# Attention's memory and eight weight pieces moved down behind the first network's weights, x and g moved up

## The chip, the cores and the metric

One Trainium2 chip, one of its cores. The metric is the time of one execution on the device in microseconds (us), as the median of several runs. The core has five engines that run side by side and meet at semaphores: TensorE (PE in the profile, its weight loads PEld), VectorE (DVE), ScalarE (ACT), GpSimd (POOL) and SyncE (SP, which here only issues DMAs). All of them read and write one on-chip memory of 128 partitions; a tensor has the same bytes in each partition. TensorE writes its sums to a second memory, in banks of 512 float32 values.

## What is computed

Three stages, each fed by the one before, all in float32 at the interface.

```python
# attention: batch 4, 8 heads, 768 positions, head size 48
for t in range(S):
    cur = einsum('bhd,bhe->bhde', u[None] * k_t, v_t)
    y[:, :, t] = einsum('bhd,bhde->bhe', r_t, state + cur)
    state = w_t[..., None] * state + einsum('bhd,bhe->bhde', k_t, v_t)
x = y, as 3072 tokens x 384
# first network: 384 -> 2048 -> 384
h = x @ w_in;  x = (h * clip(h + 3, 0, 6) / 6) @ w_out
# second network: 384 -> 1536 -> 384
xn = x / sqrt(mean(x * x) + 1e-6) * rms_g
g = xn @ w_gate;  out = (g * sigmoid(g) * (xn @ w_val)) @ w_out
```

## The kernel before

The tokens go in six tiles of 512 (TT). Weights and activations of the two networks are each kept as two float32r numbers, a rounded high part and the rest, so a product takes three matmuls for every 128 rows: high x high, high x low, low x high (`into_hidden`, lines 1035 to 1037, through `product`; `out_of_hidden`, line 1051). One weight piece, 128 hidden units wide, thus takes nine matmuls of 512 columns. The weights are the stationary operand, loaded anew for each matmul; x (in `xs`) or the hidden values g (in `gs`) are the moving operand.

Attention runs in 24 groups of 128 positions. Its steps (MEET, PREP, INV1, INV2) are spread by hand (`cycles`, `half_a`) over the 16 pieces of each pass of the first network, `run1`, so its small matmuls (lines 1104 to 1157) stand between the large ones. There are seven such passes: the first two take half a tile each (256 columns), the others 512. The last pass has no attention any more, and in it ScalarE and VectorE split the second network's weights into two parts, from a ring of ten raw pieces (`raw`) that DMAs fill (lines 477 and 776). Then `tile2` runs six times, once for each tile of the second network: in step f (0 to 11) the gate piece f, the value piece f and, from f = 2 on, the output piece f - 2. Behind step 5, in all tiles but the last, two matmuls (lines 1218 and 1219) add up the squares for the next tile, with `ones` as the stationary and `sqr` as the moving operand.

Where a second-network piece lies is fixed by `slot_up` and `pieces2`:

```python
def slot_up(j):
    return w_x[:, j] if j < NX else w_up[:, j - NX]
```

j counts gate and value pieces in turn, 0 to 23, and NX is 8. So gate and value pieces of steps 0 to 3 lie in `w_x`, those of steps 4 to 11 in `w_up`, over the first network's first weights, and the output pieces in `w_dn`. `w_x` lies in memory that attention has left: attention's tensors are allocated between `attn_mem = ExitStack()` and `attn_mem.close()` (lines 93 to 123), and what is allocated behind the close takes their place.

The allocation, `sb` and `sa`, goes upwards from 0 in the order of the code. Worked out from the shapes, in bytes of a partition (starts are rounded up to 32):

| tensor | before | after |
|---|---|---|
| w_up (2 parts x 16 pieces) | 0 to 49,152 | 0 to 49,152 |
| w_dn | 49,152 to 98,304 | 49,152 to 98,304 |
| raw | 98,304 to 113,664 | 151,168 to 166,528 |
| xs | 113,664 to 138,240 | 166,528 to 191,104 |
| act_u, act_g | 138,240 to 146,432 | 191,104 to 199,296 |
| gs | 146,432 to 162,816 | 199,296 to 215,680 |
| xo | 162,816 to 168,960 | 215,680 to 221,824 |
| ones | 169,024 to 169,536 | 221,888 to 222,400 |
| attention's tensors | 169,536 to 222,400 | 98,304 to 151,168 |
| w_x (behind the close) | 169,536 to 194,112 | 98,304 to 122,880 |
| x2, ntmp, na | 194,112 to 208,448 | 122,880 to 137,216 |
| sqr | 208,448 to 212,544 | 137,216 to 141,312 |
| ny, nt | 212,544 to 216,640 | 141,312 to 145,408 |
| gap | none | 145,408 to 151,168 |

Of the kernel before, what the change touches and what calls it, by code (L numbers as in the profile page):

```python
# [25 lines left out]
F32R = mybir.dt.float32r  # L26
# [8 lines left out]
P = 128  # L35
C = 128
NCH = S // C
PAIRS = H // 2
TT = B * C
KT = DM // P  # L40
# [14 lines left out]
PLACED = 2  # L55
# [3 lines left out]
GRING = 4  # L59
FIRST_NORM = 1  # L60
SRING = 10
# [6 lines left out]
def build(nc, decT, rkT, valN, rkN, u, u_heads, w_in, w_out, w_gate, w_val, w_out2, rms_g, out, x2_dram):  # L68
    with ExitStack() as ctx:
        def sb(name, shape, dt=F32):  # L70
            return ctx.enter_context(nc.sbuf_tensor(name, shape, dt))
# [8 lines left out]
        raw_mem.close()  # L80
        w_up = sb("w_up", [P, NF1, 2, KT * P], F32R)
        w_dn = sb("w_dn", [P, NF1, 2, DM], F32R)
        raw = sb("raw", [P, SRING, KT * P])
        xs = sb("xs", [P, 2, 2, KT, TT], F32R)
        act_u = sb("act_u", [P, 2, TT])
        act_g = sb("act_g", [P, 2, TT])
        gs = sb("gs", [P, GRING, 2, TT], F32R)
        xo = sb("xo", [P, KT, TT])
        rms_s = sb("rms_s", [P, KT])
        half = sb("half", [P, 1])  # L90
        ones = sb("ones", [P, P], F32R)

        attn_mem = ExitStack()

        def sa(name, shape, dt=F32):
            return attn_mem.enter_context(nc.sbuf_tensor(name, shape, dt))
# [21 lines left out]
        val3 = sa("val3", [P, PLACED, 2, KT, HI2])  # L118
        u_h = sa("u_h", [P, PAIRS, 2])
        last = sa("last", [P, LASTS, PAIRS * PB])  # L120
        rk_t = [xo[:, g, :].rearrange("p (a t) -> p a t", a=PAIRS) for g in range(PLACED)]
        upper = att[:, 0, 0, 0:2, :].rearrange("p a t -> p (a t)")
        attn_mem.close()
        w_x = sb("w_x", [P, NX, 2, KT * P], F32R)
# [3 lines left out]
        sqr = sb("sqr", [P, 2, TT], F32R)  # L128
        ny = sb("ny", [P, TT])
        nt = sb("nt", [P, TT])  # L130

        ps_h = [ctx.enter_context(nc.psum_tensor(f"bank{i}", [P, 512], F32)) for i in range(2)]
        acc = ctx.enter_context(nc.psum_tensor("acc", [P, KT, 512], F32))
# [1194 lines left out]
```

## Time and profile before

| | us |
|---|---|
| median of 3 runs | 956.05 (953.65 to 956.09) |
| profiled execution | 953.81 |
| its span, first to last instruction | 952.1 |
| PE busy | 934.7 (98%) |
| DVE busy | 538.8 (57%) |
| ACT busy | 358.1 (38%) |
| POOL busy | 304.8 (32%) |

The profile is of one execution. Busy shares are of the span. A matmul's start is recorded, its end is modelled, so two matmuls that follow each other overlap in the record; how fast PE works is read from the distance between starts. The granted clock is the share of full speed that the chip allowed TensorE; its mean over the span is 0.996.

### The profile page before, as it was taken

The page shows a single profiled execution, that of the slowest core. Times are in us where ns is not written, and L with a number is a line of the kernel's source. Part 1 is how long each engine was busy: PE and PEld are TensorE (multiplying, and loading weights), DVE is VectorE, ACT ScalarE, POOL GpSimd, SP SyncE. Part 2 cuts the span into 40 slices and gives each one's busy share as a digit, 9 for nine tenths or more (in the row PEclk, how much of TensorE's full clock was granted, in tenths as well). Part 3 has the DMA queues.
Part 4 walks back from the last instruction along what each step waited for, and adds up shares of the span by engine and source line. Part 5 has one row for each costly group of instructions (what it writes and reads, how often), then busy time and mean ns, then how long its engine had stood idle before and what let it go on. Part 6 is the DMA issues. An engine that isn't in the chain of part 4 may idle for free.

```text
span 952.1 us, 17493 instructions
## 1 busy us (share of the span) xinstructions
PE 934.7 (98%) x7060; PEld 782.7 (82%) x7060; DVE 538.8 (57%) x781; ACT 358.1 (38%) x756; POOL 304.8 (32%) x246
## 2 busy tenths in 40 slices
PE   7899999999999999999999999999999999999998
PEld 7789988888888888888788888888888888888887
DVE  8897986667666676313784463463373373363332
ACT  4446544444444445435464123223223222313212
POOL 5687654455445454422561011011001101102000
PEclk9999999999999999999999999999999999999999
DMA  9855433223323222004222000010000001000000
GB/s 238 239 173 143 117 94 95 59 60 104 89 68 92 62 72 80 17 9 143 84 82 67 1 34 34 1 34 33 1 33 34 1 1 66 1 1 34 1 1 33
DMA packets 32927, 60.19 MB, mean 63 GB/s; under 512 B 6096, under 2 KB 19920, under 8 KB 32848
## 3 DMA queue, kind: packets, MB, share of 16 engines
q1 hardware_dynamic: 27392, 51.67, 18.9%
q10 hardware_dynamic: 5456, 7.41, 2.6%
q8 instruction: 56, 0.92, 0.4%
q14 instruction: 23, 0.19, 0.1%
HBM read 47.46 MB, written 9.44 MB: 60 GB/s over the span
## 4 chain that ended last, share of the span: by engine, by line
PE 88%; DVE 4%; ACT 3%; issue 2%; POOL 2%; DMA 1%; SPq 0%; ACTq 0%; DVEq 0%; POOLq 0%
PE acc L1051 32%; PE bank L1035 11%; PE bank L1037 11%; PE bank L1036 11%; PE pair L1036 5%; PE pair L1035 5%; PE pair L1037 5%; PE pair L1157 2%; DVE cum L682 1%; PE pair L1104 1%; PE acc L1247 1%; PE pair L1133 1%; PE bank L1125 1%; ACT att L501 1%; DVE ki L706 1%
## 5 line engine op out<-in xcount | busy, mean ns | idle before, releaser
L1051 PE MATMUL acc<-gs,w_dn 128*128 128x512 f32 (+1 forms) x1512 | 357.1, 382 | 0.7 <-POOL gs L928 0.7
L1051 PEld LDWEIGHTS acc<-gs,w_dn 128*128 128x128 f32 x1512 | 273.0, 188 | 55.0 <-POOL gs L928 0.9
L928 POOL TENSOR_TENSOR gs<-act_g,gs 128x512 fp32r<-128x512 f32 (+1 forms) x96 | 122.2, 1273 | 208.2 <-ACT gs L535 208.0
L1035 PE MATMUL bank<-xs,w_up 128*128 128x512 f32 (+1 forms) x480 | 180.1, 375 | 5.1 <-DMA xs<-y 1.4
L1037 PE MATMUL bank<-xs,w_up 128*128 128x512 f32 (+1 forms) x480 | 176.5, 368 | 0.0
L1036 PE MATMUL bank<-xs,w_up 128*128 128x512 f32 (+1 forms) x480 | 176.5, 368 | 0.0
L769 DVE SCALAR_TENSOR_TENSOR act_g<-act_u,bank 128x512 f32<-128x512 f32 (+1 forms) x112 | 68.0, 607 | 131.9 <-ACT act_u L527 131.0
L839 DVE TENSOR_TENSOR act_u<-act_u,bank 128x512 f32<-128x512 f32 x72 | 49.5, 687 | 149.2 <-ACT act_u L595 149.2
L527 ACT ACTIVATE act_u<-bank,half 128x512 f32<-128x512 f32 (+1 forms) x112 | 70.0, 625 | 137.9 <-PE bank L1037 137.8
L1035 PEld LDWEIGHTS bank<-xs,w_up 128*128 128x128 f32 x480 | 90.4, 188 | 23.2 <-DVE act_g L769 2.9
L599 ACT ACTIVATE gs<-act_g 128x512 fp32r<-128x512 f32 x72 | 45.5, 632 | 158.8 <-DVE act_g L845 158.8
L1036 PEld LDWEIGHTS bank<-xs,w_up 128*128 128x128 f32 x480 | 90.5, 188 | 15.4
L1037 PEld LDWEIGHTS bank<-xs,w_up 128*128 128x128 f32 x480 | 90.3, 188 | 15.2
L974 POOL TENSOR_TENSOR xs<-ntmp,xs 128x512 fp32r<-128x512 f32 x18 | 27.6, 1534 | 224.2 <-ACT xs L560 224.2
L595 ACT ACTIVATE act_u<-bank 128x512 f32<-128x512 f32 x72 | 43.0, 597 | 149.4 <-PE bank L1037 149.3
L535 ACT ACTIVATE gs<-act_g 128x512 fp32r<-128x512 f32 (+1 forms) x96 | 57.3, 596 | 84.1 <-DVE act_g L769 83.5
L699 DVE RECIPROCAL ki<-cum 112x128 f32<-112x128 f32 x96 | 83.8, 916 | 0.1
L845 DVE TENSOR_TENSOR act_g<-act_u,pair 128x512 f32<-128x512 f32 x72 | 49.5, 688 | 54.9 <-PE pair L1037 54.9
L849 DVE TENSOR_TENSOR gs<-act_g,gs 128x512 fp32r<-128x512 f32 x72 | 53.2, 738 | 36.9 <-ACT gs L599 36.3
L1035 PE MATMUL pair<-xs,w_up 128*128 128x512 f32 x144 | 56.0, 389 | 0.0
L1036 PE MATMUL pair<-xs,w_up 128*128 128x512 f32 x144 | 56.0, 389 | 0.0
L1037 PE MATMUL pair<-xs,w_up 128*128 128x512 f32 x144 | 56.0, 389 | 0.0
(119 smaller groups left out, 1152.4 us busy)
## 6 DMA issues: line engine op xcount, KB each, us to landing
rkt<-in_rkT SPq DMA_DIRECT2D x48, 192.0 KB, 3.7
rkn<-in_rkN SPq DMA_DIRECT2D x22, 384.0 KB, 4.2
val<-in_valN SPq DMA_DIRECT2D x22, 256.0 KB, 3.0
dec<-in_decT SPq DMA_DIRECT2D x48, 97.5 KB, 2.7
x<-x_dram SPq DMA_DIRECT2D x6, 768.0 KB, 4.3
x_dram<-xo SPq DMA_DIRECT2D x5, 768.0 KB, 4.1
out<-xo SPq DMA_DIRECT2D x5, 768.0 KB, 3.2
raw_dn<-in_w_out SPq DMA_DIRECT2D x14, 192.0 KB, 4.5
```

The lines of the kernel that those rows point to most:

```text
L527: act.activation(act_u[:, f % 2, tok], ps_h[f % 2][:, tok], ACT.Relu, scale=1.0 / 6.0, bias=half[:, 0:1]).then_inc(s_u, 1)
L535: act.activation(gs[:, f % GRING, 0, tok], act_g[:, f % 2, tok], ACT.Copy).then_inc(s_ghi, 1)
L699: dve.reciprocal(ki[0:DP, q, p, :, :], cum[0:DP, q, p, :, 1:T1]).then_inc(s_inv, 1)
L769: dve.scalar_tensor_tensor(out=g_of(e, f), in0=act_u[:, f % 2, tok], scalar=1.0, in1=ps_h[f % 2][:, tok], op0=ALU.min, op1=ALU.mult).then_ ...
L839: dve.tensor_tensor(act_u[:, f % 2, :], act_u[:, f % 2, :], ps_h[f % 2][:, :], ALU.mult).then_inc(s_silu, 1)
L845: dve.tensor_tensor(act_g[:, f % 2, :], act_u[:, f % 2, :], ps_v[f % 2][:, :], ALU.mult).then_inc(s_h, 1)
L849: dve.tensor_tensor(gs[:, f % GRING, 1, :], act_g[:, f % 2, :], gs[:, f % GRING, 0, :].bitcast(F32), ALU.subtract).then_inc(s_hlo, 1)
L928: pool.tensor_tensor(gs[:, f % GRING, 1, tok], act_g[:, f % 2, tok], gs[:, f % GRING, 0, tok].bitcast(F32), ALU.subtract).then_inc(s_glo, 1)
L1035: pe.matmul(dst, w_hi, x_hi, start=first, stop=False)
L1036: pe.matmul(dst, w_hi, x_lo, start=False, stop=False)
L1037: last = pe.matmul(dst, w_lo, x_hi, start=False, stop=end)
L1051: last = pe.matmul(ps_o[m][:, tok], w[:, wp, m * P:(m + 1) * P], gs[:, f % GRING, xp, tok], start=f == 0 and a == 0, stop=f == nf - 1 and ...
```

## The change

It allocates the same tensors in another order. Attention's memory begins right behind `w_dn`; `w_x` and what follows it take its place as before; a new tensor `gap` of 1440 floats, which nothing reads or writes, fills up to the end of attention's memory, so that what is allocated next doesn't lie on it; then come `raw`, `xs`, `act_u`, `act_g`, `gs`, `xo`, `rms_s`, `half` and `ones`, which lay below before. The instructions of every engine, their order and their waits are the same.

```diff
@@ -80,16 +80,6 @@
         raw_mem.close()
         w_up = sb("w_up", [P, NF1, 2, KT * P], F32R)
         w_dn = sb("w_dn", [P, NF1, 2, DM], F32R)
-        raw = sb("raw", [P, SRING, KT * P])
-        xs = sb("xs", [P, 2, 2, KT, TT], F32R)
-        act_u = sb("act_u", [P, 2, TT])
-        act_g = sb("act_g", [P, 2, TT])
-        gs = sb("gs", [P, GRING, 2, TT], F32R)
-        xo = sb("xo", [P, KT, TT])
-        rms_s = sb("rms_s", [P, KT])
-        half = sb("half", [P, 1])
-        ones = sb("ones", [P, P], F32R)
-
         attn_mem = ExitStack()
 
         def sa(name, shape, dt=F32):
@@ -118,7 +108,6 @@
         val3 = sa("val3", [P, PLACED, 2, KT, HI2])
         u_h = sa("u_h", [P, PAIRS, 2])
         last = sa("last", [P, LASTS, PAIRS * PB])
-        rk_t = [xo[:, g, :].rearrange("p (a t) -> p a t", a=PAIRS) for g in range(PLACED)]
         upper = att[:, 0, 0, 0:2, :].rearrange("p a t -> p (a t)")
         attn_mem.close()
         w_x = sb("w_x", [P, NX, 2, KT * P], F32R)
@@ -128,6 +117,18 @@
         sqr = sb("sqr", [P, 2, TT], F32R)
         ny = sb("ny", [P, TT])
         nt = sb("nt", [P, TT])
+        gap = sb("gap", [P, 1440])
+
+        raw = sb("raw", [P, SRING, KT * P])
+        xs = sb("xs", [P, 2, 2, KT, TT], F32R)
+        act_u = sb("act_u", [P, 2, TT])
+        act_g = sb("act_g", [P, 2, TT])
+        gs = sb("gs", [P, GRING, 2, TT], F32R)
+        xo = sb("xo", [P, KT, TT])
+        rms_s = sb("rms_s", [P, KT])
+        half = sb("half", [P, 1])
+        ones = sb("ones", [P, P], F32R)
+        rk_t = [xo[:, g, :].rearrange("p (a t) -> p a t", a=PAIRS) for g in range(PLACED)]
```

## Rows read from the trace of the kernel before

**Rows 1.** The page: busy us, share of the span, instructions; the chain of waits.

```profile
PE 934.7 (98%) x7060; PEld 782.7 (82%) x7060; DVE 538.8 (57%) x781; ACT 358.1 (38%) x756; POOL 304.8 (32%) x246
...
PE 88%; DVE 4%; ACT 3%; issue 2%; POOL 2%; DMA 1%; SPq 0%; ACTq 0%; DVEq 0%; POOLq 0%
```

**Rows 2.** Waits of PE, first and last of 13: us in total, times, longest.

```profile
PE acc L1247 <- DVE ones L858: 3.0, 1, 3.0
...
PE pair L1157 <- issue: 0.3, 1, 0.3
```

**Rows 3.** Timeline of PE at the third pass: start us, us, what, idle before.

```profile
124.98 0.47 PE L1035 MATMUL bank<-xs,w_up 128*128 128x512 f32 x1 [1.39 <-DMA xs<-y]
```

**Rows 4.** Groups of instructions by form, PE: count, busy us, mean ns.

```profile
L1051 PE MATMUL acc<-gs,w_dn 128*128 128x512 f32 x1368 | 336.5, 392 | 0.0
L1035 PE MATMUL bank<-xs,w_up 128*128 128x512 f32 x384 | 149.7, 390 | 1.4 <-DMA xs<-y 1.4
...
L1035 PE MATMUL pair<-xs,w_up 128*128 128x512 f32 x144 | 56.0, 389 | 0.0
...
L1035 PE MATMUL bank<-xs,w_x 128*128 128x512 f32 x72 | 28.5, 396 | 0.0
```

**Rows 5.** Timeline of PE, tile 3: first matmuls of w_x pieces 0 and 1.

```profile
651.33 0.40 PE L1035 MATMUL bank<-xs,w_x 128*128 128x512 f32 x1
...
653.43 0.39 PE L1035 MATMUL pair<-xs,w_x 128*128 128x512 f32 x1
```

**Rows 6.** The same, first matmuls of w_up pieces 8 and 9.

```profile
672.26 0.39 PE L1035 MATMUL bank<-xs,w_up 128*128 128x512 f32 x1
...
674.30 0.39 PE L1035 MATMUL pair<-xs,w_up 128*128 128x512 f32 x1
```

**Rows 7.** Weight loads by tile: min/median/max ns, first and last start.

```profile
L1035 PEld LDWEIGHTS bank<-xs,w_x x72: 187/188/188, 502.1 to 890.6; 128*128 128x128 f32 x72
...
L1035 PEld LDWEIGHTS pair<-xs,w_up x144: 187/188/188, 525.1 to 941.7; 128*128 128x128 f32 x144
```

**Rows 8.** Last tile by stretch: us; busy (x) PE, PEld, DVE, ACT, POOL; clock, DMA, GB/s.

```profile
874.76:895.70 20.94, 20.94 (x92) 16.92 (x90) 8.01 (x12) 5.64 (x10) 0.00 (x0) 1.00 0.09 38
895.70:916.10 20.40, 20.40 (x92) 16.89 (x90) 6.47 (x10) 3.69 (x6) 0.00 (x0) 1.00 0.00 1
```

**Rows 9.** Timeline of PE: first tile's start, its first w_up piece, second tile's start.

```profile
502.37 0.40 PE L1035 MATMUL bank<-xs,w_x 128*128 128x512 f32 x1
...
523.30 0.39 PE L1035 MATMUL bank<-xs,w_up 128*128 128x512 f32 x1
...
576.85 0.40 PE L1035 MATMUL bank<-xs,w_x 128*128 128x512 f32 x1
```

**Rows 10.** The two matmuls with ones and sqr: min/median/max ns.

```profile
L1218 PE MATMUL bank<-sqr,ones x6: 389/389/497, 461.0 to 833.5; 128*128 128x512 f32 x6
...
L1219 PE MATMUL bank<-sqr,ones x6: 392/392/398, 461.3 to 833.7; 128*128 128x512 f32 x6
```

**Rows 11.** Timeline of PE around them, tile 3.

```profile
684.50 0.39 PE L1218 MATMUL bank<-sqr,ones 128*128 128x512 f32 x1
684.73 0.39 PE L1219 MATMUL bank<-sqr,ones 128*128 128x512 f32 x1
684.96 0.40 PE L1035 MATMUL bank<-xs,w_up 128*128 128x512 f32 x1
...
687.27 0.39 PE L1036 MATMUL pair<-xs,w_up 128*128 128x512 f32 x1
```

**Rows 12.** Groups by form: ACT's and DVE's split of the raw pieces.

```profile
L477 ACT ACTIVATE w_dn<-raw 128x384 fp32r<-128x384 f32 x12 | 6.2, 514 | 0.0
L477 ACT ACTIVATE w_x<-raw 128x384 fp32r<-128x384 f32 x8 | 3.7, 515 | 0.0
...
L776 DVE TENSOR_TENSOR w_dn<-raw,w_dn 128x384 fp32r<-128x384 f32 x12 | 12.0, 1002 | 0.0
...
L776 DVE TENSOR_TENSOR w_x<-raw,w_x 128x384 fp32r<-128x384 f32 x8 | 4.1, 552 | 0.0
```

## The prediction

> **What bounds the kernel now.** I read the page first: its busy row and its chain of waits. PE (TensorE's matmuls) is busy 98% of the span, and the chain lies on PE for 88% of it [rows 1]. The list of waits then shows 13 causes for which PE waited, from 3.0 us at the start down to 0.3, under 15 us of 952 together [rows 2]. From 125 us on, when the third pass over the first network begins [rows 3], the kernel is a stream of matmuls, back to back, so its time is their number times the pace at which they start. A list of instructions that stays as it is can become faster or slower only through that pace or, before 125 us, through the chain of DVE, ACT and DMA that attention hangs on.
>
> So the next view is the matmuls by form. Of those with 512 columns there are 3384: 1368 with weights in w_dn, 3 x 384 and 3 x 144 in w_up, 6 x 72 in w_x. They are recorded with 389 to 392 ns each, but with 394 to 396 for w_x; one line of each kind stands in [rows 4]. These ends are modelled, so I go by starts. In the timeline of the third tile of the second network, a w_x piece's nine matmuls take 2.10 us to the next piece's first (651.33 to 653.43) [rows 5], those of a w_up piece 2.04 us (672.26 to 674.30) [rows 6]. That is 233.3 against 226.7 ns each: 6.6 ns more for the same instruction.
>
> Nothing else at hand differs. Both read the same xs; the weight load takes 187 or 188 ns for w_x as for w_up [rows 7]. In the last tile, a stretch of 90 matmuls with all eight w_x pieces and one of 90 behind it take 20.94 and 20.40 us, both at a granted clock of 1.00, its full 2.4 GHz; the first has somewhat more DVE and ACT work in it, but with 8.0 and 5.6 of 20.9 us neither can hold PE up [rows 8]. What differs is where the weights lie. By the shapes, w_up and w_dn fill bytes 0 to 98,304 of each partition, w_x lies at 169,536 to 194,112. So the 6.6 ns go with the weights' place: with its height, with its offset (64 bytes past a multiple of 128, where w_up and w_dn begin at multiples of 512), or with its lying above the moving operand (xs is at 113,664 to 138,240).
>
> **The change, part by part.** It removes, adds and reorders no instruction; each engine has the same list with the same waits. The extra tensor gap is never touched. Three things move.
>
> (1) w_x goes down to 98,304, a multiple of 512, and now lies below xs. Under all three readings its matmuls take the pace of w_up. For a tile that is worth 20.94 - 20.40 = 0.54 us, with the 18 matmuls of w_dn pieces that stand in the first stretch [rows 8]. The first stretch is as long in the first tile (502.37 to 523.30) as in the last (874.76 to 895.70) [rows 8, 9]. Six tiles: 6 x 0.54 = 3.2 us. All of it is on the path, since PE doesn't wait there, and it stays gained, since the engines that supply PE have room for a pace 2.6% faster (the busy times above).
>
> (2) The moving operands go up: xs to 166,528 and gs to 199,296, both 128 bytes past a multiple of 512. I take 0. All moving operands of the 3384 matmuls lie between 113,664 and 162,816 now, and gs, from 146,432 on, has the pace of xs: the second stretch, 27 of whose 90 matmuls read gs, comes to 226.7 ns each [rows 8]. Higher up the trace of before has hardly any, so the price has to be bounded. The nearest rows are the two matmuls that add up the squares, with ones (169,024) as weights and sqr (208,448) as the moving operand. They are recorded with 389 and 392 ns [rows 10], and from the first of them to the matmul behind the second it is 0.46 us (684.50 to 684.96) [rows 11], where two matmuls take 0.467 with w_x and 0.453 with w_up. A high moving operand over high weights thus costs no more than what w_x costs, rather less. Lower end: a gain, if what costs is weights above the moving operand and the distance counts beyond that; but distances from 48 to 135 KB give one pace today. Upper end: the same 6.6 ns on each of the 2952 matmuls that don't have it now, 19.5 us. Both ends return as rivals. The value is 0 because the nearest case to the new one, a moving operand 48 KB and more above its weights (gs over w_dn), shows nothing.
>
> (3) Attention's tensors go down by 71,232 bytes; raw, act_u, act_g and xo go up. ACT's copy of a raw piece takes 515 ns into w_x and 514 into w_dn, so its time doesn't depend on the place. DVE's subtraction for the same pieces does differ, 552 ns into w_x and 1002 into w_dn [rows 12], but the high one is the quick one, so height is not what costs there. I take 0 for DVE, ACT, POOL and DMA. As for attention's small matmuls, 22 turns with some five groups each: if every group paid the 6.6 ns once, moving them down gives back 0.7 us. On the other side stands what happens when the stream is broken: behind the two of the squares, 11 matmuls take 2.54 us (684.73 to 687.27) instead of 2.49 [rows 11]. Such a restart costs 0.05 us; if moving operands higher up doubled it at the two places of each of the 22 turns, that is 2 us. Value 0, both ends in the range.
>
> **Sum.** The profiled execution took 953.8 us, its span 952.1. 953.8 - 3.2 = 950.6 for it. The median of the runs, 956.05, is 2.2 above this execution, and all four values lie between 953.65 and 956.09. By the median: 956.05 - 3.2 = 952.8 us, a ratio of 0.9966. What a measurement of this kernel can tell from no change is about 0.3%, 2.9 us; the forecast is just outside of it and may well be read as no change.
>
> **A rule against it.** The Trainium skill, page "SBUF — State Buffer", section "Who interferes with whom", says that TensorE's two read ports, for weights and for the moving operand, are its own, and that PE never waits on anyone; no page gives a matmul a pace by address. By that rule the change brings 0 instead of 3.2 us. The trace speaks against reading it so: 2.10 against 2.04 us for nine matmuls, and the same surplus in the first tile as in the last [rows 5, 6, 8, 9].
>
> **Rivals.**
> *Nothing changes.* The 6.6 ns would go with something that stays: a border for weights at 98,304 or a little above (all weights with the fast pace lie under it, and the new w_x begins exactly there), or the first four steps of a tile as such. Against the second: 72 w_x matmuls at 6.6 ns make 0.48 of the 0.54 us, so the 18 w_dn matmuls between them are hardly slower. Nothing speaks against a border. Time: 953.8, by the median 956.0. Chance 0.18.
> *The moving operand pays*, the slower side. TensorE would pay for any read above a place between 162,816 and 169,536, or for one that doesn't begin at a multiple of 256 bytes. Then each product with xs or gs starts 6.6 ns later, w_x keeps its pace, and it is 2952 x 6.6 ns = 19.5 us more, with up to 432 x 6.6 ns = 2.9 more for the matmuls of 256 columns, partly hidden under waits: 973.3 to 976.2, about 976 by the median. It decides from a few hundred matmuls on: xs alone, 1584 of the 2952, gives 10.5 us. For it: today's moving operands end right below w_x's place, so nothing shows that they are immune. Against it: the sqr rows, where the highest moving operand of all has a milder surplus than w_x [rows 10, 11]. Chance 0.17.
> *The distance counts, and without a floor.* x and g further above the weights would gain for all matmuls what w_x loses: 3.2 + 19.5 = 22.7 us, 933 by the median. Against it: the one pace for 48 to 135 KB. Chance 0.04.
> *Restarts grow*, as in (3), and eat the gain: 953 to 956 by the median. Chance 0.03.
>
> **How the numbers follow.** The forecast has 0.58. Its 3.2 us are 0.34%, so some 0.40 of the 0.58 should read as faster by over 0.3% and 0.18 as within it. Faster: 0.40 + 0.04 = 0.44. Same: 0.18 + 0.18 + 0.02 of the restarts = 0.38. Slower: 0.17 + 0.01 = 0.18. The range begins at 952.8 less 0.7 for attention's groups and less most of the 2.4 us by which the runs differ, 949.5, and ends at 956 plus 2 for the restarts, 958. It holds the forecast, the case without change and the restarts, 0.79; the two cases of some 20 us, one on either side, are left out with 0.21.
>
> **What would show it.** (1) is right if, in the profile after, w_x stands with 389 ns in the list by form, its nine matmuls take 2.04 us, and the first stretch of a tile 20.40. (2) is right if nine matmuls of xs over w_up still take 2.04 us; 2.10 there is the second rival, 2.00 or less the third. (3) is right if the third pass still begins near 125 us. W_x at 2.10 with all others at 2.04 is the first rival, and then neither the offset nor the order of the two operands was the reason. The forecast is wrong if the tiles, 74.5 us from one start to the next now (502.37 to 576.85) [rows 9], don't come to 73.9.

## The result and the profile after

The changed kernel is slower: 971.51 us (median of 4, 970.47 to 974.80) against 955.37 (median of 4, 953.65 to 956.09), a ratio of 1.0168 with a 95% interval of 1.0147 to 1.0188. That is the second rival, the moving operand pays. The profiled execution took 971.94 us, 18.1 more than that of before.

The groups of matmuls by form, PE, of the changed kernel (count, busy us, mean ns; all lines from 1035 on have moved by one) are to be set beside [rows 4]:

```profile
L1052 PE MATMUL acc<-gs,w_dn 128*128 128x512 f32 x1368 | 343.6, 397 | 0.0
...
L1036 PE MATMUL bank<-xs,w_up 128*128 128x512 f32 x384 | 151.7, 395 | 1.4 <-DMA xs<-y 1.4
...
L1036 PE MATMUL pair<-xs,w_up 128*128 128x512 f32 x144 | 56.9, 395 | 0.0
...
L1036 PE MATMUL bank<-xs,w_x 128*128 128x512 f32 x72 | 28.5, 395 | 0.0
```

All four kinds are recorded now as only w_x was before: 395 to 397 ns instead of 389 to 392. The two stretches of 90 matmuls in the last tile of the changed kernel (first with the w_x pieces, then without; length, busy time and count of PE, PEld, DVE, ACT and POOL, clock, DMA share, GB/s) are to be set beside [rows 8]:

```profile
891.38:912.38 21.00, 21.00 (x92) 16.89 (x90) 8.05 (x12) 5.62 (x10) 0.00 (x0) 1.00 0.09 39
912.38:933.38 21.00, 21.00 (x92) 16.89 (x90) 6.44 (x10) 3.69 (x6) 0.00 (x0) 1.00 0.00 0
```

Before, they took 20.94 and 20.40 us. PE is as dense as it was, its clock is the full 2.4 GHz, and the weight loads are busy for the same time (16.89 us of each stretch). Only the pace fell, to 233.3 ns on average for the matmuls of both stretches, which for those of w_x is no change. Start to start they alternate there between 229 and 237 or 238 ns, where the second stretch of before has 226 or 227 throughout. The timeline of PE in the changed kernel, at the third pass, the first tile and the second, is to be set beside [rows 3, 9]:

```profile
127.51 0.47 PE L1036 MATMUL bank<-xs,w_up 128*128 128x512 f32 x1 [1.41 <-DMA xs<-y]
...
511.18 0.40 PE L1036 MATMUL bank<-xs,w_x 128*128 128x512 f32 x1
...
587.11 0.40 PE L1036 MATMUL bank<-xs,w_x 128*128 128x512 f32 x1
```

From these and the spans, the 18.1 us by stage: 2.5 up to the third pass (127.51 against 124.98), 6.3 from there to the first tile (383.67 against 377.39), 9.3 from there to the end (459.0 against 449.7). The first part is within the scatter of the start (below), so it can't be put down to the change. In the changed kernel's waits of PE a second one of 2.2 us stands under "issue", a time in which no operand was missing:

```profile
PE pair L1105 <- issue: 2.2, 1, 2.2
PE acc L1134 <- issue: 2.2, 1, 2.2
```

In the profiles of the experiments below, all with the same attention program, the third pass begins anywhere from 124.5 to 131.8 us, in the two kernels with the lowest medians (e1, e2) at 127.2 and 130.8. So single times of two kernels can't be compared to better than a few us. Behind the third pass the profiles repeat themselves: in each of the 14, the second to the fifth tile of the second network are equally long to 0.01 us, and from the third pass to the first tile the kernels with xs and gs in step take 376.9 to 377.5 us. The experiments are read by such stretches.

### The profile page after: what moved, and what is told of

The parts are those of the page before. It is cut to its first block, busy times and chain, and to the rows that moved or that the text cites. A ratio compares the mean times of both kernels' runs of the same rounds, so it can differ in the third digit from the quotient of the medians.

```text
span 970.2 us, 17493 instructions
## 1 busy us (share of the span) xinstructions
PE 953.6 (98%) x7060; PEld 785.5 (81%) x7060; DVE 540.3 (56%) x781; ACT 358.1 (37%) x756; POOL 302.5 (31%) x246
## 4 chain that ended last, share of the span: by engine, by line
PE 91%; DVE 4%; ACT 2%; issue 2%; POOL 1%; SPq 0%; DMA 0%; DVEq 0%; ACTq 0%; POOLq 0%
PE acc L1052 34%; PE bank L1036 12%; PE bank L1037 11%; PE bank L1038 11%; PE pair L1038 5%; PE pair L1037 5%; PE pair L1036 5%; PE pair L1158 2%; DVE cum L683 1%; PE pair L1105 1%; PE acc L1248 1%; PE pair L1134 1%; ACT att L502 1%; PE bank L1126 1%; DVE ki L707 1%
## 5 line engine op out<-in xcount | busy, mean ns | idle before, releaser
L1052 PE MATMUL acc<-gs,w_dn 128*128 128x512 f32 (+1 forms) x1512 | 364.2, 386 | 0.7 <-POOL gs L929 0.7
L1036 PE MATMUL bank<-xs,w_up 128*128 128x512 f32 (+1 forms) x480 | 183.0, 381 | 3.6 <-DMA xs<-y 1.4
L1037 PE MATMUL bank<-xs,w_up 128*128 128x512 f32 (+1 forms) x480 | 179.7, 374 | 0.0
L1038 PE MATMUL bank<-xs,w_up 128*128 128x512 f32 (+1 forms) x480 | 179.5, 374 | 0.0
L1036 PEld LDWEIGHTS bank<-xs,w_up 128*128 128x128 f32 x480 | 91.5, 191 | 23.7 <-issue 2.4
L1037 PEld LDWEIGHTS bank<-xs,w_up 128*128 128x128 f32 x480 | 91.5, 191 | 17.6
L1038 PEld LDWEIGHTS bank<-xs,w_up 128*128 128x128 f32 x480 | 91.3, 190 | 17.2
L850 DVE TENSOR_TENSOR gs<-act_g,gs 128x512 fp32r<-128x512 f32 x72 | 55.4, 769 | 36.8 <-ACT gs L600 36.3
L1037 PE MATMUL pair<-xs,w_up 128*128 128x512 f32 x144 | 56.9, 395 | 0.0
L1036 PE MATMUL pair<-xs,w_up 128*128 128x512 f32 x144 | 56.9, 395 | 0.0
L1038 PE MATMUL pair<-xs,w_up 128*128 128x512 f32 x144 | 56.9, 395 | 0.0
```

The lines of the kernel that those rows point to most:

```text
L850: dve.tensor_tensor(gs[:, f % GRING, 1, :], act_g[:, f % 2, :], gs[:, f % GRING, 0, :].bitcast(F32), ALU.subtract).then_inc(s_hlo, 1)
L1036: pe.matmul(dst, w_hi, x_hi, start=first, stop=False)
L1037: pe.matmul(dst, w_hi, x_lo, start=False, stop=False)
L1038: last = pe.matmul(dst, w_lo, x_hi, start=False, stop=end)
L1052: last = pe.matmul(ps_o[m][:, tok], w[:, wp, m * P:(m + 1) * P], gs[:, f % GRING, xp, tok], start=f == 0 and a == 0, stop=f == nf - 1 and ...
```

## The experiments

What the trace of before had left undecided was which property of the place costs: height, offset, or how weights and moving operand lie to each other. Every experiment keeps the instructions as they are and moves tensors. "In step" below means that the weights and the moving operand of a matmul begin at the same place within 256 bytes; all pieces and parts within a tensor are whole multiples of 256 bytes apart (512 for weights, 2048 for xs and gs; m1 below is the exception), so one figure holds for a whole tensor. The stretches shown are of the last tile; distances from start to start that are given without a line are taken from the same traces. In the expectations, "changed kernel" is the layout of the diff above.

**e1: the changed kernel, raised by 384 bytes.** All that lies above attention's memory moves to multiples of 512: xs 166,912, gs 199,680.

```diff
-        gap = sb("gap", [P, 1440])
+        gap = sb("gap", [P, 1440 + 96])
```

> The changed kernel with gap 96 floats longer, so that raw, xs, act_u and gs lie 384 bytes higher and begin at multiples of 512 again (xs 166,912, gs 199,680); weights as in the change. Height theory (a moving operand above some 160 KB costs 6.6 ns a matmul): nothing changes, nine matmuls still take 2.10 us and the time is 971 to 972. Offset theory (an operand that does not begin at a multiple of 256 or 512 bytes costs it): nine matmuls take 2.04 us everywhere, w_x among them, and the time is 950 to 954 by the median of before, the gain first forecast included.

Measured: 951.8 us (median of 10) against 955.34 (25 runs), ratio 0.9967, interval 0.9952 to 0.9983. The two stretches of its last tile:

```profile
874.19:894.59 20.40, 20.40 (x92) 16.89 (x90) 7.99 (x12) 5.63 (x10) 0.00 (x0) 1.00 0.10 40
894.59:914.99 20.40, 20.40 (x92) 16.89 (x90) 6.50 (x10) 3.69 (x6) 0.00 (x0) 1.00 0.00 0
```

Both at 20.40, and w_x at 389 ns. With xs and gs higher than in any other kernel so far the pace is the fast one: the height of the moving operand costs nothing, 384 bytes of offset cost or save the whole 20 us (971.51 against 951.8). A tile takes 73.93 us from start to start, as [rows 9] and the gain on w_x had it.

**e2: the kernel before, w_x alone at a multiple of 512**, 169,984, as high as it was.

```diff
         attn_mem.close()
+        pad = sb("pad", [P, 112])
         w_x = sb("w_x", [P, NX, 2, KT * P], F32R)
```

> The kernel before with 448 bytes of padding ahead of w_x alone, which then begins at 169,984, a multiple of 512, as high as before. Height theory for weights: w_x stays at 2.10 us for nine, the stretch with w_x at 20.94, the time as before. Offset theory: 2.04 us for nine, a tile's first stretch 20.40, 3.2 us less in all.

Measured: 952.26 us (median of 10), ratio 0.9975, interval 0.9957 to 0.9993. The stretches of its last tile:

```profile
877.88:898.27 20.39, 20.39 (x91) 16.89 (x90) 7.98 (x12) 5.63 (x10) 0.00 (x0) 1.00 0.10 40
898.27:918.67 20.40, 20.40 (x91) 16.89 (x90) 6.51 (x10) 3.69 (x6) 0.00 (x0) 1.00 0.00 0
```

So the 6.6 ns of w_x were due to its offset too, and not to its height or to its lying above xs. Weights at 170 KB are as fast as at 0.

**e3: the kernel before, xs alone 128 bytes higher.**

```diff
+        pad_x = sb("pad_x", [P, 32])
         xs = sb("xs", [P, 2, 2, KT, TT], F32R)
+        pad_a = sb("pad_a", [P, 96])
         act_u = sb("act_u", [P, 2, TT])
```

> The kernel before with xs moved up by 128 bytes only (113,792, 128 past a multiple of 512), gs again at a multiple of 512 and w_x at 64 past one as before. Height theory: time and pace as before. Offset theory: nine matmuls of xs over w_up take 2.10 us, those of gs over w_dn 2.04 or, mixed with the others, not wholly; up to 2040 matmuls times 6.6 ns, 7 to 13 us more.

Measured: 965.47 us (2 runs), ratio 1.0105, interval 1.0084 to 1.0125. The stretches of its last tile:

```profile
886.64:907.27 20.63, 20.63 (x91) 16.90 (x90) 8.00 (x12) 5.64 (x10) 0.00 (x0) 1.00 0.10 39
907.27:928.11 20.84, 20.84 (x92) 16.89 (x91) 6.48 (x10) 3.69 (x6) 0.00 (x0) 1.00 0.00 1
```

The time is 10 us more, as the offset theory had it. In the second stretch 63 of the 90 matmuls read xs: 0.44 us over 20.40 are 7.0 ns for each. Start to start these 63 take 232.9 ns on average, 6.2 more than in step, and the 27 with gs, which are in step, 228.3: the first three or so behind each run of xs take 230 to 233. In the first stretch, w_x (64 past a multiple of 256 there, xs 128 past one) is now quicker than before, 20.63 instead of 20.94, although neither w_x nor xs is at a round address. An absolute offset can't explain that; the next run asks it outright.

**e4: everything in the kernel before 128 bytes higher.**

```diff
+        pad = sb("pad", [P, 32])
         raw_mem = ExitStack()
```

> The kernel before with everything, weights and moving operands alike, 128 bytes higher. Height theory: as before. Offset theory in absolute terms: all matmuls at 6.6 ns more, 971 to 975 us, 2.10 us for nine. If only the offset of the weights against the moving operand counts, xs over w_up and gs over w_dn keep 2.04 us, and the time is as before.

Measured: 954.18 us (median of 8), ratio 0.9985, interval 0.9970 to 0.9999. The stretches of its last tile:

```profile
875.82:896.75 20.93, 20.93 (x91) 16.91 (x90) 8.00 (x12) 5.63 (x10) 0.00 (x0) 1.00 0.09 38
896.75:917.15 20.40, 20.40 (x91) 16.90 (x90) 6.47 (x10) 3.69 (x6) 0.00 (x0) 1.00 0.00 1
```

These are the stretches of before. With all operands 128 past a multiple of 256 the pace is the fast one, and w_x, again 64 ahead of xs within 256 bytes, has its old surplus. So neither operand's address counts by itself. What counts is where the two lie to each other.

**s1 to s4: how far apart.** Four layouts of the changed kernel with xs and gs at one offset and w_x at another, by the length of gap and a pad ahead of w_x, for instance s1:

```diff
         attn_mem.close()
+        pad_w = sb("pad_w", [P, 16])
         w_x = sb("w_x", [P, NX, 2, KT * P], F32R)
...
-        gap = sb("gap", [P, 1440])
+        gap = sb("gap", [P, 1456])
```

The pad and the gap have 24 and 1528 floats in s2, 72 and 1432 in s3, 96 and 1448 in s4.

> The changed kernel with xs and gs 256 bytes past a multiple of 512 over w_up and w_dn at 0, and w_x at 64 past one, so the moving operand lies 256 ahead of the weights' place within 512 bytes (192 for w_x). Theory that the place within 256 bytes counts: nine matmuls take 2.04 us outside the w_x stretch, some 952 us. Theory that the place within 512 bytes counts (one weight load reads 512 bytes of a partition): 2.10 us or another pace, up to 970 us.

> The same with xs and gs 64 bytes past a multiple of 512 and w_x at 96, so 64 ahead for most matmuls, 32 behind for w_x. Theory that any offset against each other costs 6.6 ns: 2.10 us for nine, some 970 us. Theory that only a multiple of 128 in between costs, or only weights that lie ahead: 2.04 us for most, some 952 us. Before, weights 64 ahead cost the 6.6 ns, so w_x at 32 ahead should cost it under either theory.

> The same with xs and gs at 384 and w_x at 288: 384 ahead (the same as 128 behind) for most, 96 ahead for w_x. Any offset costs: 2.10 us for nine throughout, some 970 us. If the pace is a function of the offset that differs by its size, this gives two more points of it, somewhere between 2.04 and 2.10 us.

> The same with xs and gs at 32 and w_x at 384: 32 ahead for most, 352 behind (160 ahead) for w_x. Any offset costs: 2.10 us for nine. If a small offset is harmless, 2.04 us for most and some 952 us.

Measured, one execution each, beside 957.02 of the kernel before: 960.71, 961.15, 970.27 and 972.90 us. The stretches of the last tile of s1:

```profile
881.66:902.59 20.93, 20.93 (x91) 16.91 (x90) 8.01 (x12) 5.64 (x10) 0.00 (x0) 1.00 0.09 38
902.59:922.99 20.40, 20.40 (x91) 16.89 (x90) 6.47 (x10) 3.69 (x6) 0.00 (x0) 1.00 0.00 1
```

of s2:

```profile
881.59:902.52 20.93, 20.93 (x91) 16.90 (x90) 7.99 (x12) 5.63 (x10) 0.00 (x0) 1.00 0.10 39
902.52:923.12 20.60, 20.60 (x91) 16.90 (x90) 6.47 (x10) 3.69 (x6) 0.00 (x0) 1.00 0.00 0
```

of s3:

```profile
889.95:910.92 20.97, 20.97 (x91) 16.90 (x90) 8.02 (x12) 5.62 (x10) 0.00 (x0) 1.00 0.09 39
910.92:931.84 20.92, 20.92 (x92) 16.96 (x90) 6.46 (x10) 3.69 (x6) 0.00 (x0) 1.00 0.00 0
```

and of s4:

```profile
892.23:913.28 21.05, 21.05 (x92) 16.93 (x90) 8.04 (x12) 5.62 (x10) 0.00 (x0) 1.00 0.10 39
913.28:934.28 21.00, 21.00 (x92) 16.87 (x90) 6.43 (x10) 3.69 (x6) 0.00 (x0) 1.00 0.00 0
```

256 bytes apart is as good as in step, so the period is 256 bytes or a divisor of it; 128 apart costs the full surplus, so it is 256. s2 met neither of its two theories: at 64 bytes a matmul loses 2.2 ns, not 6.6 and not nothing. s3 and the changed kernel have the same 128 bytes within 256, yet 20.92 and 21.00 us. That is not the difference of 256 bytes in place: the changed kernel's own first tile has stretches of 20.92 and 20.95 us (511.18 to 532.10 and on to 553.05), with the starts at the distances of s3, and in the middle of its second stretch goes over to the alternation of 229 and 238. So at one offset there is more than one repeating pattern, and a figure off step is good to about 1 ns. s1's time of 960.71 doesn't contradict its fast second stretch: its third pass began only at 131.8 us. The expectation for s1 named 952 us; I hadn't taken that scatter into account. Behind the third pass s1 takes 827.2 us, as before (827.1).

**f1 and f2: is anything better than in step?** The same with xs and gs at 16 and 48 (the tensors are 8 floats longer and read from the fifth on) and w_x at 32 and 224.

```diff
-        xs = sb("xs", [P, 2, 2, KT, TT], F32R)
+        xs = sb("xs", [P, 4 * KT * TT + 8], F32R)[:, 4:4 + 4 * KT * TT].rearrange("p (a b k t) -> p a b k t", a=2, b=2, k=KT)
```

> The layout of e1 with xs and gs 16 bytes past a multiple of 256, w_x 32 past one (16 behind for it). If 226.7 ns is the floor and only an exact match within 256 bytes reaches it: 227 to 234 ns, 952 to 971 us. If a small lead is better still, fewer than 2.04 us for nine and a time below 950.

> The same with xs and gs at 48, w_x at 224 (80 ahead for it). Offsets of 32 and 64 gave 233.3 and 228.9 ns, so 48 should lie between or at either of them: 960 to 971 us. Below 2.04 us for nine would show a better place than an exact match.

Measured, one execution each, beside 954.97 of the kernel before (median of 5): 968.87 and 968.74 us. The stretches of f1's last tile:

```profile
888.42:909.62 21.20, 21.20 (x92) 17.09 (x90) 8.02 (x12) 5.62 (x10) 0.00 (x0) 1.00 0.10 38
909.62:930.46 20.84, 20.84 (x91) 16.92 (x90) 6.44 (x10) 3.69 (x6) 0.00 (x0) 1.00 0.00 0
```

of f2's:

```profile
888.27:909.11 20.84, 20.84 (x91) 16.90 (x90) 8.04 (x12) 5.62 (x10) 0.00 (x0) 1.00 0.10 39
909.11:930.11 21.00, 21.00 (x91) 17.00 (x90) 6.44 (x10) 3.69 (x6) 0.00 (x0) 1.00 0.00 0
```

Together: place of the moving operand less that of the weights, modulo 256, and the length of a stretch of 90 matmuls. The figures for all 90 come from second stretches; those for w_x from first ones, where 72 of the 90 have the offset named, and the last column is the mean distance from start to start of these 72 alone.

| offset (bytes) | all 90: us, ns each | from |
|---|---|---|
| 0 | 20.40, 226.7 | before, e1, e2, e4, s1 |
| 16 | 20.84, 231.6 | f1 |
| 32 | 21.00, 233.3 | s4 |
| 48 | 21.00, 233.3 | f2 |
| 64 | 20.60, 228.9 | s2 |
| 128 | 21.00 and 20.92, 233.3 and 232.4 | after, s3 |

| offset | stretch with w_x: us | from | the 72 with w_x: ns each |
|---|---|---|---|
| 64 | 20.63 | e3 | 229.2 |
| 80 | 20.84 | f2 | 231.1 |
| 96 | 20.97 | s3 | 233.3 |
| 160 | 21.05 | s4 | 234.1 |
| 192 | 20.94, 20.93, 20.93 | before, e4, s1 | 233.3 |
| 224 | 20.93 | s2 | 233.3 |
| 240 | 21.20 | f1 | 236.4 |

Of the twelve offsets tried none is below 226.7 ns. 64 is a cheap one, in two layouts, and 16 bytes already cost 4.9 ns. The dearest is 240, 16 bytes the other way: 9.7 ns. In the first stretches the other 18 matmuls have the second stretch's offset, so the lengths of these stretches are not clean figures for one offset.

**e5 and m1: who pays.** e5 is e1 with gs alone 128 bytes higher. m1 is e1 with the low part of x 128 bytes off the high part's place, so that one in three matmuls with xs is out of step.

```diff
+        pad_g = sb("pad_g", [P, 32])
         gs = sb("gs", [P, GRING, 2, TT], F32R)
+        pad_o = sb("pad_o", [P, 96])
```

```diff
-        xs = sb("xs", [P, 2, 2, KT, TT], F32R)
+        xs = sb("xs", [P, 2, 2, KT * TT + 32], F32R)[:, :, :, 0:KT * TT].rearrange("p a b (k t) -> p a b k t", k=KT)
```

> The aligned version of the changed kernel (e1) with gs alone 128 bytes higher: xs over w_up and w_x in step, gs over w_dn 128 ahead. Theory that each matmul pays for its own pair of operands: the 1368 matmuls over w_dn start up to 6.6 ns later, 952 plus up to 9.0 us, and nine of xs over w_up keep 2.04 us. Theory that one misplaced tensor spoils the whole stream: 2.10 us for xs over w_up too, 971.

> e1 with the low part of x 128 bytes past the high part's place, so that one in three of the matmuls with xs is out of step with its weights. Own pair: about a third of 6.6 ns on average, nine matmuls in about 2.06 us, some 4 us more than e1. Whole stream spoiled: 2.10 us for nine, more than 10 us.

Measured: e5 962.97 us (median of 4) against 954.97 (5 runs), ratio 1.0074, interval 1.0044 to 1.0104; m1 954.56 (one execution). The second stretches of the last tiles, e5:

```profile
905.55:926.22 20.67, 20.67 (x92) 16.89 (x90) 6.44 (x10) 3.69 (x6) 0.00 (x0) 1.00 0.00 0
```

and m1:

```profile
896.13:916.67 20.54, 20.54 (x91) 16.88 (x90) 6.50 (x10) 3.69 (x6) 0.00 (x0) 1.00 0.00 0
```

m1: 21 of the 90 matmuls are out of step, 0.14 us for them, 6.7 ns each. Start to start they take 234 or 235 ns, and the 69 others 225 to 227: each pays for its own pair. e5: 27 are out of step, 0.27 us, 10 ns each. By the starts, 0.17 us of it is at the 27 themselves (232.9 ns each) and 0.10 at the matmuls in step that follow: behind each run of nine the next five take 230, 236, 228, 233 and 230 ns, and then it is 227 again. So the surplus is paid by the matmuls that are out of step and by the few behind them, until the stream has settled. The theory that one misplaced tensor spoils the stream (21.00) is out. e5's whole cost against e1, by the ratios 1.0% or 10 us and behind the third pass of the profiles 9.7, is a little over the 9.0 of the expectation, for the same reason; m1's there is 4.3, for an expectation of some 4.

## Why the prediction was wrong

**What bounds the kernel.** Right. The kernel went as its pace went, with PE at 98% before and after.

**The step that failed is (2), the value 0 for moving the operands up**, and with it the reading in the first part on which it rested. Behind the third pass the profile of the changed kernel takes 842.70 us and that of e1, where the same operands lie 384 bytes higher still, 823.75: going up to a place that is out of step cost 19.0 us where the sum had 0, close to the 19.5 that (2) gave as its upper end. With the 3.3 us gained on w_x it makes the 15.6 that the change costs there. The 6.6 ns were put down to "the weights' place", with offset as one of three readings, but offset of the weights by themselves. A fourth reading, offset against the moving operand, was not on the list. With it both facts of the old trace fall in place: w_x (64 within 256 bytes) against xs (0) is out of step, everything else in step. And the reason given for 0, that gs over w_dn shows nothing at 48 KB and more, spoke about distance only: gs at 146,432, xs at 113,664 and both first weights' places are all multiples of 512, so no pair in step could show what being out of step costs. The paragraph itself noted that xs and gs go to 128 past a multiple of 512 and gave no price for it.

The sqr rows were read wrongly too. Ones (169,024) and sqr (208,448) are both 64 past a multiple of 256, so they are in step; their 0.46 us [rows 11] was taken as evidence that a high moving operand is nearly harmless. It is harmless, as e1 shows, but the rows said nothing about the offset that the change brought in.

**(1), the gain on w_x.** Not in the changed kernel: w_x came out of one misplacement (192) into another (128), 21.00 us for its stretch. "Under all three readings its matmuls take the pace of w_up" held literally, but w_up's pace fell. The 3.2 us themselves were sized rightly: e2, with 448 bytes of padding and no move at all, is 3.3 us shorter than before behind the third pass of the profiles, and e1, which differs from the changed kernel by 384 bytes, has 20.40 in both stretches and a ratio of 0.9967 (interval 0.9952 to 0.9983), where the forecast had 0.9966.

**(3), the rest of the move.** Right as far as can be seen: attention's own tensors moved by 71 KB in e1, and from the third pass to the first tile it takes 377.3 us, where before had 377.4. The sign named for it, a third pass that begins near 125 us, was of no use, since that moment scatters over 7 us.

**The rule.** The Trainium skill, "SBUF — State Buffer", section "Who interferes with whom", has PE never wait on anyone. That page speaks of engines in each other's way, and nothing here shows another engine in PE's way: the second stretches have 6.4 to 6.5 us of DVE, 3.69 of ACT and none of POOL whatever their pace. But by that rule the change was to bring 0, and as a statement about PE's pace it isn't borne out: one and the same matmul takes from 226.7 to 236.4 ns by the places of its own two operands, and in m1 it is every third one with xs that does.

**The rivals.** The second was the right one in sign, in kind and roughly in size. Its forecast was 19.5 to 22.4 us; the medians differ by 16.1, and 15.6 of the profile's 18.1 lie behind the third pass. In the second network it is 9.3 for a forecast of 1512 x 6.6 ns = 10.0: the w_dn pieces between the w_x pieces were partly slow already (229.8 ns), so moving them cost less. In the first network it is 6.3 for 1440 x 6.6 = 9.5. One part of the difference is visible: the 1.05 us that PE waited for the first squares disappear. In the profiles in step this wait is 0.55 to 1.16 us long, in m1, s2, e3, e5 and f1 0.13 to 0.54, and in f2, s3 and s4 there is none, so a slower stream seems to use up what POOL was late by. The matmul line of before:

```profile
460.97 0.50 PE L1218 MATMUL bank<-sqr,ones 128*128 128x512 f32 x1 [1.05 <-POOL sqr L970]
```

and of the changed kernel:

```profile
468.78 0.50 PE L1219 MATMUL bank<-sqr,ones 128*128 128x512 f32 x1
```

The rest, some 2 us, is a surplus that was there before. Behind each of attention's groups the next six to nine matmuls over w_dn run slowly in step too, most at 228 to 236 ns. Over all of them, start to start, the w_dn matmuls of these passes took 229.7 ns before and 233.9 after, 4.2 more instead of 6.6; those of w_up took 227.0 and 232.9. Of the two causes that this rival named, a height between 162,816 and 169,536 is refuted by e1, and a start off a multiple of 256 was near but wrong: e4 has every operand off it and loses nothing. Its chance of 0.17 was too low. The evidence against it (gs, sqr) was evidence against height, and half of the rival stood without any. The first rival, a border near 98,304 or the first four steps of a tile as such, is refuted by e1 and e2, the third, distance without a floor, by e1, and the fourth, dearer restarts, by the 377.3 us of e1's passes.

## What to carry to other kernels

Where float32r matmuls of 512 columns run back to back with a weight load for each, let the stationary and the moving tensor begin at the same place within 256 bytes; a pad of some hundred bytes behind small tensors is enough, and here it was worth 2% between the worst and the best layout of the same program. A re-ordering of memory is a change of offsets too: list each operand's start modulo 256 before and after. And when two groups differ in one place, write down what every other group has in common in that respect, or its silence will be read as evidence.

## What the runs showed of the hardware

The pace of these matmuls depends on the operands' places against each other modulo 256 bytes, and 16 bytes are enough to show. It doesn't depend on height: weights between 0 and 194 KB and moving operands between 113 and 216 KB gave 226.7 ns. That an exact match is best of twelve offsets is measured; why is not. A collision of the weight load with the read of the moving operand would fit, as m1 and e5 show the cost at the matmuls out of step, but no run separates that from other mechanisms. The loads run beside the matmuls (16.89 us of load in 20.40), so the weights that matter may also be those of the next matmul; in these layouts its offset is the same nearly everywhere.

The matmuls of 256 columns don't show the effect. Those in float32r, for which the second rival had up to 2.9 us, start 120 ns apart in the median before and 119.5 (over w_dn) or 120 (over w_up) after. The plain float32 ones have act_g as the moving operand over raw_dn; act_g (142,336) is in step before and 128 out of step after (195,200), and their row is the same in the two kernels, 25.2 us busy and 400 ns. In e1, where they are in step again, it is 24.7 and 395, but from start to start it is 216 ns in the median in all three. The line of before:

```profile
L1085 PE MATMUL acc<-act_g,raw_dn 128*128 128x256 f32 x96 | 25.2, 400 | 0.0
```

and of the changed kernel:

```profile
L1086 PE MATMUL acc<-act_g,raw_dn 128*128 128x256 f32 x96 | 25.2, 400 | 0.0
```

The best version found is e1, 951.8 us, with e2 (952.26) the same within its interval; both are faster than the kernel before, by 0.3 and 0.25%.
